# Head products of a fused attention and routed-MLP kernel as 64x64 quadrants, two query tiles at a time

### What is the reference?

```python
kv = np.einsum('bhsd,bhse->bhde', k, v)            # batch 8, heads 8, seq 576, head_dim 64
out = np.einsum('bhsd,bhde->bhse', q, kv)
x = out / np.sqrt(np.mean(out * out, -1, keepdims=True) + 1e-06) * g_norm
x = x.transpose(0, 2, 1, 3).reshape(4608, 512)
h = x @ w_in                                       # 512 -> 2048
x = np.maximum(h, 0.0) ** 2 @ w_out                # 2048 -> 512
logits = x @ w_gate + modality_bias[modality_id]   # 8 experts, the best one is taken
out[mask] = gate_w[mask, None] * (np.maximum(x[mask] @ w1[e], 0.0) @ w2[e])   # 512 -> 1024 -> 512
```

### What was edited?

Each pair of heads had one product with a 128x128 block-diagonal matrix whose other blocks were zero. Now each head has a product of its own for each 64 query rows, with 64 rows of the array and 64 columns, and the two heads of a pair write to two banks. Two query tiles are multiplied in one run of 64 instructions (an fp32 product here is two instructions, so a tile had 8 or, where a batch ends in it, 16, and has 32 now), ScalarE squares both after it, and both are turned in one run. The places of norm, turns and row scaling move with it.

```diff
              (10, "turn", 0), (11, "turn", 1), (12, "turn", 2), (12, "turn", 3),
-             (15, "scale", 0), (16, "scale", 1), (19, "scale", 2), (20, "scale", 3)]
+             (17, "scale", 0), (18, "scale", 1), (18, "scale", 2), (20, "scale", 3)]
     ATTEND = [(5, "kv", 0), (5, "kv", 1), (10, "kv", 2), (10, "kv", 3),
-              (8, "qT", 0), (14, "heads", 0), (17, "xT", 0),
-              (15, "qT", 1), (18, "heads", 1), (21, "xT", 1),
-              (19, "qT", 2), (22, "heads", 2), (25, "xT", 2),
-              (23, "qT", 3), (26, "heads", 3), (29, "xT", 3)]
+              (8, "qT", 0), (12, "qT", 1), (14, "pair", 0), (14, "heads", 0), (15, "heads", 1), (19, "xT", 0), (19, "xT", 1),
+              (16, "qT", 2), (20, "qT", 3), (22, "pair", 1), (22, "heads", 2), (23, "heads", 3), (27, "xT", 2), (27, "xT", 3)]
...
-        kv_sb = [kv_all[:, n, :, :] for n in range(2)]
+        kv_flat = kv_all[:, :, :, :].rearrange("p n k t -> p (n k t)")
+        kv_sb = [kv_flat[:, n * HP * DH:(n + 1) * HP * DH].rearrange("p (k e) -> p k e", e=DH) for n in range(2)]
+        qT_sb = [tile_T[:, :, :], kv_flat[:, D:2 * D].rearrange("p (k t) -> p k t", t=P)]
...
+        def heads_in(banks, t):
+
+            return banks[:, :].rearrange("p (b s k e) -> p s k b e", b=2, s=2, k=HP)[:, t % 2, :, :, :]
...
+        xn_of = [xn[:, :], kv_flat[:, D:2 * D]] * 2
...
-                multiply_heads(a, t, tile_T[:, :, :], ps_heads[t])
-
-            def multiply_heads(a, t, qT_from, out_bank):
+                else:
+                    pe.wait_ge(x_lo_done, a.count(TILES, 2))
+                for t in (2 * pair, 2 * pair + 1):
+                    pe.wait_ge(qT_done, a.count(TILES, t + 1))
+                    multiply_heads(a, t, qT_sb[t % 2], ps_ab)
+
+            def multiply_heads(a, t, qT_from, banks):
+
                 for hp in range(HP):
-                    for batch, lo, hi in q_parts(a, t):
-                        last = pe.matmul(out_bank[lo:hi, hp * P:(hp + 1) * P], qT_from[:, hp, lo:hi], kv_sb[batch % 2][:, hp, :],
-                                         start=True, stop=True)
+                    for lo in (0, SP):
+                        batch = (a.c * GROUP + t * P + lo) // S
+                        for b in range(2):
+                            at = b * 512 + t % 2 * 256 + hp * DH
+                            last = pe.matmul(banks[lo:lo + SP, at:at + DH], qT_from[b * DH:(b + 1) * DH, hp, lo:lo + SP],
+                                             kv_sb[batch % 2][b * DH:(b + 1) * DH, hp, :], start=True, stop=True)
                 last.then_inc(heads_ps, 1)
...
-                if what == "heads":
-                    act.wait_ge(heads_ps, a.count(TILES, n + 1))
-                    act.activation(xn[:, :], ps_heads[n][:, :], ACT.Square).then_inc(squares_done, 1)
+                if what == "heads" and n % 2 == 0:
+                    act.wait_ge(heads_ps, a.count(TILES, n + 2))
+                    act.wait_ge(xT_ps, a.count(TILES, n))
+                    for t in (n, n + 1):
+                        act.activation(by_pair(xn_of[t]), heads_in(ps_ab, t), ACT.Square).then_inc(squares_done, 1)
...
-                    dve.wait_ge(squares_done, a.count(TILES, n + 1))
+                    dve.wait_ge(squares_done, a.count(TILES, n - n % 2 + 2))
```

More of the change, by code:

```diff
@@ L254, in routed_mlp_program, with x_in, by_pair, by_bank @@
         ps_y = [bank("ps_y0")] + [ps_early[:, n * 512:(n + 1) * 512] for n in range(2)] + [bank("ps_y3")]
-        ps_a = bank("ps_a")
-        ps_b = bank("ps_b")
+        ps_ab = ctx.enter_context(nc.psum_tensor("ps_ab", [P, 1024], F32))
+        ps_a, ps_b = (ps_ab[:, n * 512:(n + 1) * 512] for n in range(2))
         ps_qT_first, ps_heads_first, ps_xT_first = (
-            (ps_h[0], ps_h[1], ps_y[3], ps_y[2]), (ps_b, ps_y[0], ps_y[1], ps_h[0]), (ps_y[3], ps_y[2], ps_a, ps_h[1]))
-        ps_heads = ps_xT = (ps_b, ps_a, ps_b, ps_a)
+            (ps_h[0], ps_h[1], ps_y[3], ps_y[0]), (ps_ab, ps_ab, ps_early, ps_early), (ps_y[3], ps_y[0], ps_h[1], ps_a))
+        def heads_in(banks, t):
+            return banks[:, :].rearrange("p (b s k e) -> p s k b e", b=2, s=2, k=HP)[:, t % 2, :, :, :]
+        def x_in(t):
+            return ps_ab[:, :].rearrange("p (b s j t) -> p s b j t", b=2, s=2, j=2)[:, t % 2, :, :, :]
+        def by_pair(ap):
+            return ap.rearrange("p (k b e) -> p k b e", k=HP, b=2)
+        def by_bank(ap):
+            return ap.rearrange("p (b j) t -> p b j t", b=2)
+        xn_of = [xn[:, :], kv_flat[:, D:2 * D]] * 2
         ps_strips, ps_logits, ps_prefix, ps_gate = (
@@ L414, in routed_mlp_program @@
         FIRST_KV = HP * 32 - HP // 2 * 16
-        MADE = 14
+        MADE = 12
         NORM_STEPS = 13
@@ L454, in fetch_q_blocks @@
                                   rows.rearrange("b h (j p) d -> p (b h j) d", p=QUAD)).then_inc(signal, 16)
-        Q_AT = (1, 5, 7, 9)
+        Q_AT = (1, 4, 6, 8)
         def load_q(eng, a, c, first_hp):
@@ L653, in _ @@
             pool.memset(y_sb[:, 2, 0:EARLY + LIST_COLS], 4.0 * N).then_inc(made, 1)
-            pool.memset(kv_sb[0][:, :, :], 0.0).then_inc(made, 1)
-            pool.memset(kv_sb[1][:, :, :], 0.0).then_inc(made, 1)
             pool.memset(before[:, :, :], 0.0).then_inc(made, 1)
@@ L661, in _ @@
                       allow_small_or_imprecise_dtypes=True).then_inc(made, 1)
-            pool.wait_ge(made, 12)
+            pool.wait_ge(made, 10)
             pool.memset(list_base[:, 0:1], 0.0).then_inc(made, 1)
@@ L879, in multiply_kv, with heads @@
                 last.then_inc(kv_ps, 1)
-            def heads(a, t, route):
-                pe.wait_ge(qT_done, a.count(TILES, t + 1))
-                if t == 0:
+            def heads(a, pair, route):
+                if pair == 0:
                     pe.wait_ge(kv_done, min(a.c + 1, B))
@@ L887, in heads @@
                         pe.wait_ge(gate_spread, a.shifted(-2).count(1, 1))
-                elif t >= 2:
-                    pe.wait_ge(x_lo_done, a.count(TILES, t - 1))
-                multiply_heads(a, t, tile_T[:, :, :], ps_heads[t])
-            def multiply_heads(a, t, qT_from, out_bank):
-                for hp in range(HP):
-                    for batch, lo, hi in q_parts(a, t):
-                        last = pe.matmul(out_bank[lo:hi, hp * P:(hp + 1) * P], qT_from[:, hp, lo:hi], kv_sb[batch % 2][:, hp, :],
-                                         start=True, stop=True)
+                else:
[4 more added lines that the diff above has]
+            def multiply_heads(a, t, qT_from, banks):
+                for hp in range(HP):
+                    for lo in (0, SP):
[4 more added lines that the diff above has]
+                                             kv_sb[batch % 2][b * DH:(b + 1) * DH, hp, :], start=True, stop=True)
                 last.then_inc(heads_ps, 1)
             def transpose_x(a, t):
-                pe.wait_ge(xn_done, a.count(TILES, t + 1))
+                pe.wait_ge(xn_done, a.count(TILES, t - t % 2 + 2))
                 for k_ in range(KC):
-                    last = pe.transpose(chunks(ps_xT[t][:, :])[:, k_, :], xn[:, k_ * P:(k_ + 1) * P], ident[:, :])
+                    last = pe.transpose(x_in(t)[:, k_ // 2, k_ % 2, :], xn_of[t][:, k_ * P:(k_ + 1) * P], ident[:, :])
                 last.then_inc(xT_ps, 1)
@@ L942, in other @@
                     kv(a, n)
-                elif what == "heads":
+                elif what == "pair":
                     heads(a, n, route)
@@ L1160, in other @@
             def other(what, n, a, r, route):
-                if what == "heads":
-                    act.wait_ge(heads_ps, a.count(TILES, n + 1))
-                    act.activation(xn[:, :], ps_heads[n][:, :], ACT.Square).then_inc(squares_done, 1)
+                if what == "heads" and n % 2 == 0:
[3 more added lines that the diff above has]
+                        act.activation(by_pair(xn_of[t]), heads_in(ps_ab, t), ACT.Square).then_inc(squares_done, 1)
                 elif what == "xT":
-                    act.wait_ge(xT_ps, a.count(TILES, n + 1))
-                    act.activation(xT[a.c % 2][0][:, :, n * P:(n + 1) * P], chunks(ps_xT[n][:, :]), ACT.Copy,
+                    act.wait_ge(xT_ps, a.count(TILES, n - n % 2 + 2))
+                    act.activation(by_bank(xT[a.c % 2][0][:, :, n * P:(n + 1) * P]), x_in(n), ACT.Copy,
                                    scale=g_col[:, 0:1]).then_inc(x_hi_done, 1)
@@ L1193, in _ @@
             for t in range(TILES):
-                act.wait_ge(heads_ps, t + 1)
-                act.activation(xn_first[t], ps_heads_first[t][:, :], ACT.Square).then_inc(squares_done, 1)
+                act.wait_ge(heads_ps, t - t % 2 + 2)
+                act.activation(by_pair(xn_first[t]), heads_in(ps_heads_first[t], t), ACT.Square).then_inc(squares_done, 1)
             for n in range(4):
@@ L1317, in inverse_rms, with normalise @@
                 return y
-            def normalise(out_ap, heads_bank, y):
```

(26 more changed lines are left out.)

### What does the profiler show before the change?

The page is one execution under the profiler, slowest core; times in us unless marked ns, Lnnn a source line. Parts: engine busy times, 40 slices in busy tenths (PEclk is TensorE's granted clock), DMA queues, the critical chain, the costliest instruction groups (busy, mean ns, idle before and its releaser), DMA issues. The chain is left out here.

```text
span 1369.3 us, 21186 instructions
## 1 busy us (share of the span) xinstructions
PE 1340.1 (98%) x6823; PEld 1099.9 (80%) x6823; DVE 832.7 (61%) x1795; ACT 551.0 (40%) x1097; POOL 502.8 (37%) x589
## 2 busy tenths in 40 slices
PE   5999999999999999999999999999999999999997
PEld 5887887887888888878887887877788888888886
DVE  3476574574573674664665755556666666666665
ACT  3443334334233233333333333334455454455543
POOL 2643232222132232132232234504555555555551
PEclk9999999999999999999999999999999999999999
DMA  8644636666666566567564565966995113851270
GB/s 233 187 109 150 200 113 206 190 133 205 188 144 202 164 152 212 162 146 213 147 161 150 145 159 173 280 220 170 330 355 205 50 46 132 300 198 48 76 262 21
DMA packets 224809, 237.50 MB, mean 173 GB/s; under 512 B 100142, under 2 KB 143054, under 8 KB 224722
## 3 DMA queue, kind: packets, MB, share of 16 engines
q1 hardware_dynamic: 173042, 210.67, 50.3%
q0 software_dynamic: 9472, 19.96, 4.6%
q10 hardware_dynamic: 42208, 5.79, 2.6%
HBM read 148.07 MB, written 89.30 MB: 173 GB/s over the span
## 5 line engine op out<-in xcount | busy, mean ns | idle before, releaser
L689 POOL TENSOR_TENSOR stage<-stage,stage_hi 128x512 f32<-128x512 f32 x128 | 171.9, 1343 | 534.6 <-ACT stage_hi L1158 534.4
L1515 DVE TENSOR_TENSOR g_sb<-g_sb 128x512 f32<-128x512 f32 x144 | 101.8, 707 | 297.5 <-ACT g_hi L1215 292.8
L1213 ACT ACTIVATE g_sb<-ps_h 128x512 f32<-128x512 f32 x144 | 86.1, 598 | 448.7 <-DVE g_lo L1519 221.8
L834 PE MATMUL ps_h<-xT_hi,weights 128*128 128x512 f32 (+1 forms) x580 | 230.5, 397 | 0.0
L834 PE MATMUL ps_y<-g_hi,weights 128*128 128x512 f32 x576 | 228.0, 396 | 0.0
L836 PE MATMUL ps_h<-xT_hi,weights 128*128 128x512 f32 (+1 forms) x580 | 225.7, 389 | 0.0
L835 PE MATMUL ps_h<-xT_lo,weights 128*128 128x512 f32 (+1 forms) x580 | 225.3, 388 | 0.0
L836 PE MATMUL ps_y<-g_hi,weights 128*128 128x512 f32 x576 | 224.4, 390 | 0.0
L835 PE MATMUL ps_y<-g_lo,weights 128*128 128x512 f32 x576 | 224.3, 389 | 0.0
L1243 ACT ACTIVATE kv_sb<-ps_h 32x256 f32<-32x256 f32 x384 | 143.9, 375 | 120.3 <-PE ps_h L1010 109.4
L1010 PE MATMUL ps_y<-weights,xT_hi 128*128 128x512 f32 x656 | 176.9, 392 | 0.7 <-DVE xT_lo L1695 0.7
(11 more groups left out here) (267 smaller groups left out, 1723.8 us busy)
## 6 DMA issues: line engine op xcount, KB each, us to landing
stage<-in_moe_w SPq DMA_DIRECT2D x128, 256.0 KB
w_hi<-stage_hi SPq DMA_DIRECT2D x128, 256.0 KB
w_lo<-stage SPq DMA_DIRECT2D x128, 256.0 KB
weights<-w_hi SPq DMA_DIRECT2D x32, 1024.0 KB
weights<-w_lo SPq DMA_DIRECT2D x32, 1024.0 KB, 7.3
rows<-y_sb SPq DMA_DIRECT2D x36, 256.0 KB, 8.5
k_sb<-in_k SPq DMA_DIRECT2D x28, 160.0 KB, 3.4
v_sb<-in_v SPq DMA_DIRECT2D x28, 160.0 KB, 3.3
```

Source lines behind the costliest of these rows:

```text
L689: pool.tensor_tensor(stage[n % 2][:, :], stage[n % 2][:, :], stage_hi[n % 2][:, :].bitcast(F32), ALU.subtract).then_inc(split_lo, 1)
L834: pe.matmul(out_ap, lhs[0], rhs[0], start=start, stop=False)
L1213: act.activation(g_sb[:, :], ps_h[c % 2][:, 0:GROUP], ACT.Relu).then_inc(h_read, 1)
L1515: dve.tensor_tensor(g_sb[:, :], g_sb[:, :], g_sb[:, :], ALU.mult).then_inc(g_done, 1)
```

### What were the times without the change?

| | before |
|---|---|
| median of 3 runs | 1372.0 us (1371.12 to 1374.06) |
| span of the profiled execution | 1369.3 us |
| TensorE matmul busy | 1340.1 us (98%) |
| VectorE busy | 832.7 us (61%) |
| ScalarE busy | 551.0 us (40%) |
| GpSimd busy | 502.8 us (37%) |
| TensorE busy, 210 to 290 us | 80.00 of 80.00 us, granted clock 1.00 |
| TensorE busy, 290 to 370 us | 79.82 of 80.00 us, granted clock 1.00 |

### Did it help?

Run time went up by 1.4%.

The kernel after the change takes 1391.95 us (median of 4 runs, 1391.44 to 1393.8), the kernel before 1371.99 us: ratio 1.014, 95% interval 1.0125 to 1.0156. It is 20 us slower.

The account below looks back on a forecast made before the run. The prediction took TensorE to bound the nine changed groups: 1372 us, less 10 us for cheaper products, plus 6 us for late norms, gave 1368 us, with a range of 1358 to 1384 us.

Parts of the forecast that it names:

- TensorE bounds the groups: In the nine changed groups TensorE is busy throughout at full clock, so its savings count unless another engine becomes late.
- the pair of tiles would cost about 1.26 us: Head products on TensorE: 64 instructions at 16.5 ns plus shape changes, against 1.9 us before; saves about 10 us.
- two norms in a row would cost about 1 us in each of seven groups: VectorE in chunks 7, 8 and 11, 12: the last chunk late by about 1 us, about 6 us given back.
- The chunk of 8.35 us: A chunk with a norm through ScalarE and VectorE, about 7.5 us without its turn, against 5.45 us of TensorE products.
- The sum: Whole kernel: 1372 - 10 + 6 = 1368 us.
- The way to a slower kernel that I named: Quadrant products at 33 ns: a pair takes 2.3 us, 6 us more in all, 1384 us; chance of slower 0.32.

### Why was the prediction wrong?

The main cause of the 20 us: the change normalises two tiles in a row and lets TensorE go on to their turns, and to the next pair, only when both are through, and VectorE and ScalarE, which have the MLP's chunks to serve in between, need longer for that than TensorE's products last. TensorE's waits for the norm at the turns rose from 2.4 to 18.8 us, and 7.3 us of waits for the low part of the first pair's turned rows are new; in the longest, of 5.09 us, the granted clock also fell, to 0.59 and 0.73 in the mean of two windows of 5 us. With two of three Newton rounds left out of the norm, and nothing else touched, the changed kernel took 1361.5 us and the unchanged one 1366.0 us: 30.5 us less against 6.0 us less, so that 24.5 us hang on the length of the norm in the changed kernel alone.

Point by point:

- That TensorE bounds the groups, and that its savings come through as long as nobody is late: right, and the condition was what mattered. When the same 64 products a pair went over all 128 rows of the array instead of 64, about 0.85 us longer a pair, the changed kernel with the short norm became 11.8 us slower (by the ratios to the unchanged kernel timed next to each), and the one with the full norm, where TensorE stood anyway, only 5.2 us.
- That the pair of tiles would cost about 1.26 us at four products at once, and save 0.64 us a pair, about 10 us in 16 pairs: right for a pair. The 64 instructions took 1.09 and 1.24 us. With the short norm in both, a usual group took 97.3 us in the changed kernel and 98.6 us in the unchanged one, 0.65 us a pair. The 10 us were never seen whole: even with the short norm the nine groups together were only 6.2 us shorter, as the changed kernel still had 3.6 us of waits in them and the unchanged one 0.4.
- That two norms in a row would cost about 1 us in each of seven groups, 6 us: this is the step that failed. That norms crowded together make TensorE wait was right, and so was the length of the two chunks that hold them (14.9 us, where 15 were assumed); the wait itself was looked for at the wrong place, and with it the size went wrong. I held the end of each chunk's low part `g_lo` against the second product that reads it, and found it late by 1 us; the trace of the changed kernel shows no wait of TensorE for a `g_lo` at all. TensorE did its queue in order and came to the second pair's products at place 22, and to its turns at place 27, before those second products. The moment at which the norm of the second tile is done had to be held against place 27. From the end of the pair's products to the end of the second norm it was 15.3 us, against about 13.6 us of products: 1.47 or 1.48 us of wait in five of the eight groups, 1.70, 2.20 and 5.09 us in the others. At place 22 the second pair waited about 1 us for the low part of the first pair's turned rows; on VectorE three row scalings, 3.00 us, stand in the chunk ahead of it. These two make 2.5 us a group, where I had 0.9.
- What that length is made of was not looked at. The chunk of 8.35 us that served as the measure holds a small norm step of 1.41 us, where most take 0.17; the unchanged kernel has one of 1.39 to 1.48 us at its third norm in every group that routes, and a whole chunk without a norm follows there. In the changed kernel the first small step of the second pair's first norm took 1.78 or 1.79 us in five groups, 1.6 us more than 0.17 and so by itself more than the wait of 1.47 us. How much of the wait hangs on this was not run.
- The first group was not looked at. There three small steps of the second pair's first norm and two of its second took 1.1 to 1.2 us instead of 0.17, the wait was 5.09 us, and the clock fell in it. That group alone ends 7.0 us later than before. The sum had no term for the clock, which took about 2.8 us here and 1.7 us in the eighth group.
- The way to a slower kernel that I named, products at 33 ns each, did not happen: they took 17 to 19 ns. A slower time, up to 1384 us, was allowed for that wrong reason only, and the measured 1392 us lies above it.

What stays open: the third group loses 4.0 us, with two waits that the usual group does not have, 0.71 us for a turn of queries and 1.25 us at the turns of the first pair. ScalarE stands 7.00 us in it between two chunks, with eight query loads issued in that time, and starts its sixth chunk 4.3 us later in the group than in the unchanged kernel. The short norm does not mend this: the group then took 99.8 us against 97.3 of a usual one. The query loads were moved as well; this was not tried alone. In the sixth group the same chunk starts 1.3 us later, and two chunks on it is made up.

### What carries over to other kernels?

When work of two tiles is put together on the engine that bounds the kernel, list every instruction in its queue that waits for the other engines' results, and for each compare two lengths: the products that lie before it in the queue, and the chain of the other engines with all that stands between in their own queues. Here two waits of 1.0 and 1.5 us a group outweighed the 1.3 us that the cheaper products of two pairs saved. Moving the turns alone moved the stand to another reader of the same late engine (16 us less of waits at the turns, and 10 us of waits for `g_lo` in their place), while shortening the late engine's chain took the waits at the turns from 18.8 to 1.7 us. Products in pairs with the turns placed tile by tile, as the unchanged kernel has them, were not run.

### What did the runs show of the hardware?

- Fp32 products of 64x64x64 on quadrants, with the two row halves writing to two banks, went at 17 to 19 ns an instruction; the same count of products over all 128 rows went at 32 ns.
- In the groups of the changed kernel the granted clock fell at waits of 5.09 us and 2.20 us, and not at one of 1.70 us; the waits of the short-norm kernel, 1.67 us at most in the loop, left it at 1.00. The length of the wait does not decide alone: with only the second pair's turns moved, the clock fell at waits of 3.02 and 2.05 us (0.81 and 0.66 in windows of 5 us) and stayed at 1.00 at one of 2.58 us.
- VectorE steps on 128x8 elements, 0.17 us as a rule, took up to 1.2 us in the first group and up to 2.0 us in later ones. These rows of the kernel after show a long one, its usual neighbour and what GpSimd did meanwhile, in the first group and in the sixth:

```profile
104.45 1.29 POOL L702 TENSOR_TENSOR stage<-stage,stage_hi 128x512 f32<-128x512 f32 x1
104.55 1.21 DVE L1330 TENSOR_SCALAR norm<-norm 128x8 int32<-128x8 int32 x1
105.80 0.17 DVE L1332 TENSOR_TENSOR norm<-norm 128x8 f32<-128x8 f32 x1
...
612.73 1.79 DVE L1326 TENSOR_SCALAR norm<-norm 128x8 f32<-128x8 f32 x1
613.18 1.30 POOL L702 TENSOR_TENSOR stage<-stage,stage_hi 128x512 f32<-128x512 f32 x1
614.56 0.17 DVE L1329 TENSOR_SCALAR norm<-norm 128x8 int32<-128x8 int32 x1
```

Both long steps end within 0.04 us of the end of a GpSimd subtraction (105.76 and 105.74 us, 614.52 and 614.48 us). That GpSimd is the reason was not tested by itself.
